# Linear attention and two mixtures in one kernel: expert passes forwards and backwards, another order of the first tile, and y copied by two engines

### What is the reference?

```python
# attention: 4 batches, 8 heads, 768 tokens, head size 48
f = 1.0 / (1.0 + np.exp(-f_logit))
for t in range(S):
    state = f[:, :, t, :, None] * state + np.einsum('bhd,bhe->bhde', k[:, :, t], v[:, :, t])
    y[:, :, t] = np.einsum('bhd,bhde->bhe', q[:, :, t], state)
x = y.transpose(0, 2, 1, 3).reshape(3072, 384)
# mixture of 4 experts, every token through every expert
p = probs / (probs.sum(-1, keepdims=True) + 1e-09)
for e in range(4):
    h = np.maximum(x @ w1[e], 0.0)            # 384 -> 1024
    out += p[:, e:e + 1] * (h @ w2[e])        # 1024 -> 384
# second mixture
a, b = out @ m2w1, out @ m2w2
result = (a * b @ w3) @ w_out
```

### What was edited?

The visits are put in another order. Before: experts 0 to 3 over tiles 0 and 1, then over tiles 2 to 5. After: expert 0 visits tile 0 alone, tile 1 is visited first by expert 1 and by expert 0 later, and passes run over the tiles alternately forwards and backwards, so that a tile is often followed by itself. x is split anew (`x_split`), and the sums stored and loaded, only where the tile changes (`CHANGED`, `LEFT`, `TAKEN_UP`). The numbers of products between attention pieces change. The planes of the next tile (f, q, k) are asked for between the levels of the tile before. In the first tile the diagonal sums, the preparation of tile 1, the splits of the first weights and the parts of w34 have other places in the order. Of the first tile's second half of y, ScalarE copies one part and VectorE two, and the DMAs are issued from two queues.

```diff
-    PIECES_AFTER = [{"level": 1, "selected": 3, "turn_k": 1, "update": 1, "state": 1, "diag": 2, "y": 2, "tile": 5}] * 2 + [
-        {"level": 3, "selected": 4, "turn_k": 4, "update": 3, "state": 3, "diag": 3, "y": 6, "tile": 6}] * (NT - 2)
+    PIECES_AFTER = [{"level": 3, "selected": 4, "turn_k": 3, "update": 3, "state": 3, "y": 3, "tile": 3}] * 2 + [
+        {"level": 3, "selected": 4, "turn_k": 3, "update": 3, "state": 3, "y": 4, "tile": 4}] * (NT - 2)
...
-    GROUPS = (range(0, 2), range(2, NT))
-    DIRECT = len(GROUPS[0])
-    PASSES = [(g, tiles) for tiles in GROUPS for g in range(E)] + [(E, range(NT))]
+    DIRECT = 2
+    LATER = range(DIRECT, NT)
+
+    PASSES = [(0, [0]), (1, [0, 1]), (2, [1, 0]), (3, [0, 1]), (0, [1, *LATER]),
+              (1, LATER[::-1]), (2, LATER), (3, LATER[::-1]), (E, range(NT))]
...
+    CHANGED = [u for u, (g, t) in enumerate(VISITS) if u == 0 or g == E or t != VISITS[u - 1][1]]
+    LEFT = [u for u in range(E * NT) if u + 1 in CHANGED]
+    TAKEN_UP = [u for u in ADDED if u in CHANGED]
...
+                if 0 < t < NT - 1:
+                    steps.append(("plane_load", t + 1, li % NHALF, (0, 2, 1)[li // NHALF]))
...
-                if t == 0 and p0 and li == NL - 1:
-                    steps.append(("prepare", 1, 0, PAIRS))
                 yield "selected"
             for h in halves_here:
                 steps.append(("turn_k", t, h))
-                if t == 0 and h == 0:
+                if p0 == 0 and h == halves_here[0]:
                     for c in (2, 3):
-                        steps.append(("diag_mult", t, c))
+                        if t == 0:
+                            steps.append(("diag_mult", t, c))
+                        steps.append(("diag_sum", t, c))
+                        if t + 1 < NT:
+                            steps.append(("diag_load", t + 1, c - 2))
...
-                if step == 14:
+                if step == 3:
                     steps.append(("probs_load",))
-                if step in (11, 13, 14, 16):
-                    steps.append(("half_split", 0, (11, 13, 14, 16).index(step)))
-                if step == 17:
+                if step in (11, 14):
+                    steps.append(("half_split", 0, (11, 14).index(step)))
+                if step == 12:
+                    steps.append(("probs_norm",))
+                if step == 16:
                     steps.append(("half_load", 1, 0))
+                run(att)
+                if step == 25:
+                    steps.append(("half_split", 0, 2))
+                    steps.append(("half_split", 0, 3))
                     steps.append(("half_load", 1, 1))
-                    steps.append(("probs_norm",))
-                run(att)
...
+                    if u + 1 == CHANGED[1] and ft == FT - 2:
+                        while ("y_out", 1, NHALF - 1) not in steps:
+                            run(att)
+                        steps.append(("x_split", 1, 0))
...
-                if ft == 4 and 0 < g < E:
+                if ft == 4 and u in TAKEN_UP:
                     steps.append(("x2_load", u))
...
+                            if u in TAKEN_UP:
+                                w.wait_ge(x2_loaded, 16 * (TAKEN_UP.index(u) + 1))
+                            elif u - 1 in BEGUN:
+                                w.wait_ge(*sums_taken(u - 1, m))
+                            else:
+                                w.wait_ge(summed, added_value(u - 1, m))
...
-                    for b, out_rows, rows in ((0, slice(0, ROWS), slice(0, ROWS)), (1, slice(0, D), slice(64, ROWS)),
-                                              (1, slice(64, ROWS), slice(0, D))):
+                    for b, out_rows, rows in (Y_COPIES[:1] if (t, h) == LAST_OF_FIRST else Y_COPIES):
...
+                    if (t, h) == LAST_OF_FIRST:
+                        w.wait_ge(y_copied[h], y_copied_value(t, h, 2))
+                        w.wait_ge(y_second_copied, 2)
+                        for to, rows, kt in y_pieces(h)[SYNC_PIECES:]:
+                            eng.dma_start(x_raw[to, kt, :], yT[h][rows[0], rows[1], :]).then_inc(y_landed[h], 16)
...
+                elif what == "y_out" and tuple(index) == LAST_OF_FIRST:
+                    t, h = index
+                    w.wait_ge(y_done[h], t + 1)
+                    for b, out_rows, rows in Y_COPIES[1:]:
+                        bank = banks[bank_of["y", t, h, b]]
+                        eng.tensor_copy(y_turned(h, out_rows, b),
+                                        bank[rows, :].rearrange("p (g n) -> p g n", n=HALF)).then_inc(y_second_copied, 1)
```

More of the change, by code:

```diff
@@ L62, in build @@
     Y_PIECES = 5
-    PIECES_AFTER = [{"level": 1, "selected": 3, "turn_k": 1, "update": 1, "state": 1, "diag": 2, "y": 2, "tile": 5}] * 2 + [
-        {"level": 3, "selected": 4, "turn_k": 4, "update": 3, "state": 3, "diag": 3, "y": 6, "tile": 6}] * (NT - 2)
+    PIECES_AFTER = [{"level": 3, "selected": 4, "turn_k": 3, "update": 3, "state": 3, "y": 3, "tile": 3}] * 2 + [
+        {"level": 3, "selected": 4, "turn_k": 3, "update": 3, "state": 3, "y": 4, "tile": 4}] * (NT - 2)
     STATE_PARTS = 4
     WARM = {0: 7, 2: 2}
-    W34_AFTER_PART = {3: 2, 4: 1, 5: 1, 6: 1, 7: 1, 8: 2, 9: 1, 10: 2, 11: 1, 12: 2, 13: 1, 14: 3, 15: 1, 16: 2, 17: 1, 18: 1, 19: 5, 20: 3}
-    GROUPS = (range(0, 2), range(2, NT))
-    DIRECT = len(GROUPS[0])
-    PASSES = [(g, tiles) for tiles in GROUPS for g in range(E)] + [(E, range(NT))]
+    W34_AFTER_PART = {3: 2, 4: 1, 5: 1, 6: 1, 7: 1, 8: 1, 9: 1, 10: 1, 11: 1, 12: 1, 13: 1, 14: 1, 15: 1, 16: 1, 17: 1, 19: 2, 21: 2, 22: 1, 23: 1, 24: 1, 25: 1, 26: 4}
+    DIRECT = 2
+    LATER = range(DIRECT, NT)
+    PASSES = [(0, [0]), (1, [0, 1]), (2, [1, 0]), (3, [0, 1]), (0, [1, *LATER]),
+              (1, LATER[::-1]), (2, LATER), (3, LATER[::-1]), (E, range(NT))]
     VISITS = [(g, t) for g, tiles in PASSES for t in tiles]
     PASS_OF = [i for i, (g, tiles) in enumerate(PASSES) for t in tiles]
-    BEGUN = [u for u, (g, t) in enumerate(VISITS) if g == 0]
-    ADDED = [u for u, (g, t) in enumerate(VISITS) if 0 < g < E]
+    BEGUN = [u for u, (g, t) in enumerate(VISITS) if t not in [tile for g, tile in VISITS[:u]]]
+    ADDED = [u for u, (g, t) in enumerate(VISITS) if g < E and u not in BEGUN]
+    CHANGED = [u for u, (g, t) in enumerate(VISITS) if u == 0 or g == E or t != VISITS[u - 1][1]]
+    LEFT = [u for u in range(E * NT) if u + 1 in CHANGED]
+    TAKEN_UP = [u for u in ADDED if u in CHANGED]
+    X_SECOND = CHANGED.index(E * NT)
     TILES = ((0, 0), (1, 1), (0, 1), (1, 0))
+    LAST_OF_FIRST, SYNC_PIECES = (0, NHALF - 1), 3
     with ExitStack() as ctx:
@@ L186, in unit_parts @@
                     yield "update"
[L187 to L191, removed]
             if cut_up:
-                yield "update"
+                steps.append(("diag_set", t, p0, p1))
+            yield "update"
             for part in range(STATE_PARTS):
                 steps.append(("state", t, p0, p1, part))
-                if cut_up:
+                if cut_up or part % 2:
                     yield "state"
[L198 to L201, removed]
+            if not cut_up:
+                steps.append(("diag_set", t, p0, p1))
+                if p0:
+                    steps.append(("prepare", 1, 0, PAIRS))
+                yield "diag"
             for h in halves_here:
@@ L204, in unit_parts @@
                 steps.append(("y_out", t, h))
+                if h == 0 and 0 < t < NT - 1:
+                    steps.append(("prepare", t + 1, 0, PAIRS))
                 if h == NHALF - 1:
@@ L209, in unit_parts @@
                         steps.append(("keep_state", t))
-                    if t + 2 < NT:
-                        loads.extend(("plane_load", t + 2, half, plane) for half in range(NHALF) for plane in range(3))
                 yield "tile" if h == NHALF - 1 else "y"
         def attention(steps):
-            later, loads, part = [], [], 0
+            later, part = [], 0
             for t in range(NT):
@@ L235, in attention @@
                         part += 1
-                        if t < DIRECT and did == "y":
+                        if t == 0 and did == "y":
                             later.append((part + 1, [("x_split", t, 0)]))
-                        elif t < DIRECT and did == "tile":
+                        elif t == 0 and did == "tile":
                             later.append((part, [("x_split", t, 1), ("x_split", t, 2)]))
@@ L289, in split_early, with reloaded @@
             def split_early(u):
-                return 1 < u < U_ALL - 1 and PASS_OF[u] != PASS_OF[u + 1]
+                return 1 < u and u + 1 in CHANGED and PASS_OF[u] != PASS_OF[u + 1]
+            def reloaded(u):
+                return u in CHANGED and CHANGED.index(u) >= DIRECT
             def reload(u):
                 g, t = VISITS[u]
-                while g == 0 and ("y_out", t, NHALF - 1) not in steps:
```

(96 more changed lines are left out.)

13 lines of the change are left out of this document (5 added, 8 removed).

### What does the profiler show before the change?

The page is one execution under the profiler, slowest core; times in us unless marked ns, Lnnn a source line. Parts: engine busy times, 40 slices in busy tenths (PEclk is TensorE's granted clock), DMA queues, the critical chain, the costliest instruction groups (busy, mean ns, idle before and its releaser), DMA issues.

```text
span 1312.3 us, 26266 instructions
## 1 busy us (share of the span) xinstructions
PE 1276.1 (97%) x11842; PEld 1034.8 (79%) x11842; DVE 521.1 (40%) x718; ACT 348.5 (27%) x583; POOL 296.8 (23%) x219
## 2 busy tenths in 40 slices
PE   9888899999989999999999999999999999999998
PEld 5566678878878787888888888888888888888887
DVE  5665465665545565422222322232222222222222
ACT  1422314314214323213211321132213222222221
POOL 2313024134143361002111321142314401001000
PEclk9988889999999999999999999999999999999999
DMA  9864334645436223212422342234423010010000
GB/s 293 233 209 133 98 118 153 195 133 187 148 97 220 100 105 106 81 56 70 163 81 81 103 154 80 81 113 145 128 81 113 32 48 24 24 49 24 24 25 24
DMA packets 60544, 142.18 MB, mean 108 GB/s; under 512 B 6096, under 2 KB 30800, under 8 KB 60432
## 3 DMA queue, kind: packets, MB, share of 16 engines
q1 hardware_dynamic: 60432, 140.50, 33.4%
HBM read 108.97 MB, written 29.93 MB: 106 GB/s over the span
## 4 chain that ended last, share of the span: by engine, by line
PE 92%; DVE 3%; issue 2%; DMA 1%; ACT 1%; SPq 0%; POOL 0%; DVEq 0%; POOLq 0%; ACTq 0%
PE acc L1016 13%; PE hps L1016 12%; PE acc L1018 12%; PE acc L1017 12%; PE hps L1017 12%; PE hps L1018 12%; PE ring L1040 5%; PE ring L1016 2%; PE ring L1018 2%; PE ring L1017 2%; PE acc L1113 2%; PE ring L1101 1%; PE acc L1181 1%; PE ring L1065 1%; PE ring L1087 1%
## 5 line engine op out<-in xcount | busy, mean ns | idle before, releaser
L976 DVE SCALAR_TENSOR_TENSOR h_lo<-hps,h_hi 128x512 fp32r<-128x512 f32 x192 | 132.7, 691 | 437.0 <-ACT h_hi L838 436.8
L1016 PE MATMUL hps<-x_hi,w_half_hi 128*128 128x512 f32 x720 | 286.1, 397 | 4.0 <-DVE x_lo L953 3.8
L1017 PE MATMUL hps<-x_lo,w_half_hi 128*128 128x512 f32 x720 | 282.2, 392 | 2.7 <-issue 2.7
L1018 PE MATMUL hps<-x_hi,w_half_lo 128*128 128x512 f32 x720 | 282.2, 392 | 0.0
L838 ACT ACTIVATE h_hi<-hps 128x512 fp32r<-128x512 f32 x192 | 114.9, 599 | 577.0 <-PE hps L1018 576.8
L1016 PE MATMUL acc<-h_hi,w_half_hi 128*128 128x512 f32 x576 | 230.0, 399 | 0.0
L1018 PE MATMUL acc<-h_hi,w_half_lo 128*128 128x512 f32 x576 | 227.0, 394 | 2.4 <-issue 2.4
L1017 PE MATMUL acc<-h_lo,w_half_hi 128*128 128x512 f32 x576 | 227.1, 394 | 0.0
L723 POOL TENSOR_TENSOR w_half_lo<-raw,w_half_hi 128x768 fp32r<-128x768 f32 x72 | 135.0, 1880 | 220.2 <-ACT w_half_hi L830 220.2
L1016 PEld LDWEIGHTS hps<-x_hi,w_half_hi 128*128 128x128 f32 x720 | 136.3, 189 | 34.0 <-DVE x_lo L953 4.7
L1018 PEld LDWEIGHTS hps<-x_hi,w_half_lo 128*128 128x128 f32 x720 | 136.2, 189 | 31.9 <-issue 2.9
(11 more groups left out here) (86 smaller groups left out, 1280.4 us busy)
## 6 DMA issues: line engine op xcount, KB each, us to landing
raw<-w SPq DMA_DIRECT2D x32, 768.0 KB, 5.8
x_dram<-x SPq DMA_DIRECT2D x24, 768.0 KB, 3.7
x_raw<-y_dram SPq DMA_DIRECT2D x22, 768.0 KB, 4.7
fqk<-att_in SPq DMA_DIRECT2D x36, 448.0 KB, 9.2
x<-x_dram SPq DMA_DIRECT2D x18, 768.0 KB, 5.7
p_bc<-probs_dram SPq DMA_DIRECT2D x24, 256.0 KB, 5.3
qn_sb<-qn_in SPq DMA_DIRECT2D x24, 192.0 KB, 3.4
kn_sb<-kn_in SPq DMA_DIRECT2D x24, 192.0 KB, 3.9
```

What stands on the lines that cost most here:

```text
L976: eng.scalar_tensor_tensor(lo[:, :], hps[s % 2][:, :], 0.0, hi[:, :].bitcast(F32), ALU.max, ALU.subtract).then_inc(h_lo_done, 1)
L1016: eng.matmul(bank, l_hi, r_hi, start=start, stop=False)
L1017: eng.matmul(bank, l_hi, r_lo, start=False, stop=False)
L1018: return eng.matmul(bank, l_lo, r_hi, start=False, stop=stop)
```

### What were the times without the change?

| what | before |
|---|---|
| median of three runs | 1313.44 us (1310.54 to 1314.09) |
| profiled execution, its own time | 1314.13 us |
| its span in the trace | 1312.3 us |
| TensorE busy | 1276.1 us, 97% of the span |
| VectorE, ScalarE, GpSimd busy | 521.1, 348.5, 296.8 us |
| mean granted TensorE clock | 0.987 |
| HBM read, written | 108.97 MB, 29.93 MB |

### What happened to the run time?

Faster: a run takes 0.58% less time than it did.

The changed kernel took 1305.69 us (median of nine runs, 1302.62 to 1309.79); the kernel before 1312.32 us (median of its nine). The ratio is 0.9942, with a 95% interval of 0.9923 to 0.9962: 0.6% faster, about 7 us. The profiled executions lie 11.2 us apart in their spans (1301.1 against 1312.3), since the one after is among the quicker of its kernel (its own time was 1303.20 us).

What follows compares the result with a forecast made beforehand. TensorE was taken to bound the kernel nearly everywhere. 10 us back between the first two tiles' hand-overs and about 2 us at the first made 1313.4 less 12, about 1301 us; range 1288 to 1313 us in 8 of 10 cases.

Steps and rivals of the forecast that it cites:

- the main term: Between the first and second tile's hand-overs, TensorE loses 17 to 18 us in chained waits; 10 us expected back.
- two others: The first hand-over, shortened by about 2 us, and later tiles, kept at about the old spacing.
- The low clock: The low clock starting at 93 us, after the first hand-over, was forecast to stay; no gain counted.
- The first hand-over: Tile 0's y into x: the split copy and two issuing queues shorten it by about 2 us.
- The strongest way to the other side: First pass: TensorE waits for weight splits, or earlier diagonal sums delay the first tile's state; 15 us lost (slower: 0.11).
- Later tiles: Attention pieces of the later tiles have about the old spacing; no gain or loss counted.
- Reloads of x and of sums: Where the tile stays the same, reloads of x fall away; they were hidden, so no gain counted.

### Why was the prediction right, and where its terms were wrong?

The forecast was 1301 us, from 12 us of gain; the kernel took 1305.69 us, inside the range, with about 7 us of gain. The direction and the main mechanism were right. That the sum came near is luck: the main term was about 10 us too low, and two others together about 12 us too high. A product below is one matmul of the mixtures; lost time is what TensorE spends idle or at a low clock, an estimate with every operation counted at its undisturbed duration, sure to 1 to 3 us.

- **Main cause, right in kind, half in size.** The forecast saw TensorE losing 18 us while tile 1's attention was pressed into one visit (one expert over one tile), and expected 10 back. Measured: between 94 and 230 us TensorE's lost time fell from 20.6 to 0.5 us, with 68 triples of products done from 93 to 157.5 us where 39 were, at a granted clock of 0.97 instead of 0.85. It takes both halves of the change, more products between tile 1's levels (the spacing) and a due date one visit later. With the old tight spacing under the new visit order the kernel took 1316.47 us, and 10.7 us of the 20.6 were still lost; with the new spacing under the old visit order it took 1316.31 us, and 24.8 us were lost. The kernel before, beside them, took 1313.9 us. So the later due date alone saves a third to a half of the lost time, the spacing alone none, and both together nearly all. The spacing lets VectorE's scaling and selecting (2.3 us and 1.3 to 2.5 us a level) run behind products; the later due date gives enough products for it.
- **The low clock was assumed to stay.** This is why the term was too small: between 94 and 230 us the idle time fell by 10.9 us, about the 10 forecast, and the other 9 of the 20 us are time at a low clock, which the forecast left as it was. Before, TensorE came into this stretch at a low clock after gaps (2.2 us idle between 86 and 94 us, granted clock 0.84) and kept falling back. Afterwards it comes in from w34 without a gap from 86 to 110 us, at full clock. To come in so is not enough: with the old tight spacing it did too, and the clock was 0.86 between 110 and 157.5 us, with 10 us idle there. The Trainium skill, page "TensorE: Matmul & The Clock Gate", section "What's actually happening", says that the throttled state is the default and activity releases it; the trace agrees: products of 0.23 us (2.4 GHz) follow the unbroken stretch, and products of 0.43 us (1.2 GHz) the 1.33 us gap at 114.36 us.
- **The first hand-over (y of tile 0 by DMA into x) gets 2 us shorter: wrong in sign.** Up to 94 us TensorE lost 6.6 us more than before, and the first product of the mixture starts at 94.30 us instead of 86.45. The split of the first third of x stood ahead of the second half's states in VectorE's order, and waited 9.85 us for a DMA and ScalarE's part of the split. With this split alone moved behind the states the kernel took 1297.14 us, 8.5 less. The two engines copying y, from which the 2 us came, change nothing that shows (1303.88 us without them): x is complete at 90.3 us, but TensorE is busy with w34 until 94.3 us. The step that failed was to subtract a shortened chain without asking whether TensorE waits at its end. The Trainium skill, page "Perfetto Trace Analysis", section "Per-engine timelines", calls VectorE a strict FIFO; the trace agrees, with 9.85 us of waiting ahead of states that run on at once when the split is moved.
- **The strongest way to the other side** named two things. That TensorE would wait for the splits of weights did not happen (0.2 us). That something earlier in VectorE's order would hold up the first tile's states did happen, but it was the split of x and not the diagonal sums, and it cost 7 to 9 us (by lost time and by the medians), not 15.
- **Later tiles: "about the old spacing" was wrong by 3.5 us.** By the numbers of the diff a tile has 74 groups of three products instead of 83, but above all the piece between the states and y is gone, and y now follows the last states by three groups of products, about 2 us. TensorE waited there 8.5 us. With six more groups put between, these waits were gone and the kernel took 1298.60 us, 7.1 less.
- **Reloads of x and of sums were hidden: right, as far as it shows.** There are 17 MB of traffic less, and equal times between 700 and 900 us. What they cost in the stretches with gaps was not tried alone.

What stays open: whether the gains of the moved split (8.5 us) and of the products ahead of y (7.1 us) add up was not tried. Nor was the rest of the first tile's new order: in its levels TensorE waits 4.5 us for issue, against 1.1 us before, and still 4.2 us with the split moved.

### What carries over to other kernels?

When work of a slower engine is woven into a full TensorE, two numbers must fit together: the products between two dependent pieces (they must cover the other engine's time for a piece) and the products left until the last piece is due; both together bought 20 us of TensorE's time here, the later due date alone 7 to 10 us, the wider spacing alone nothing. Check for each in-order engine what stands behind every instruction that waits for a DMA: one such wait, at the wrong place in the list, cost 7 to 9 us against the 20 won. And a shortened chain counts only where the busiest engine waits at its end.

### What did the runs show of the hardware?

Small VectorE operations with two inputs in SBUF were drawn out to the length of a GpSimd one beside them. The states' additions and multiplications take 0.36 us, but up to 1.9 us while GpSimd splits weights (three operations from 331.41 to 337.20 us). First VectorE's timeline of the changed kernel, then GpSimd's:

```profile
333.63 1.88 DVE L957 TENSOR_TENSOR states<-states,faded 112x192 f32<-112x192 f32 x1
335.54 1.88 DVE L954 TENSOR_TENSOR faded<-states,fqk 112x192 f32<-112x192 f32 x1
337.45 0.36 DVE L957 TENSOR_TENSOR states<-states,faded 112x192 f32<-112x192 f32 x1
```

```profile
331.41 5.79 POOL L767 TENSOR_TENSOR w_half_lo<-raw,w_half_hi 128x768 fp32r<-128x768 f32 x3
```

This lengthens the wait of y for the states: from 328.86 to 335.51 us four of them took 1.33 to 1.88 us each, with a split of h between (0.68 us, its usual length; one of its inputs is in PSUM), while GpSimd was busy without a break, first with sums, then with weights. The Trainium skill, page "SBUF — State Buffer", section "Who interferes with whom", says that a VectorE instruction with two SBUF inputs contends with a GpSimd one that reads SBUF, and calls the ports they share an exclusive lock. These rows agree: 1.88 us of the one beside 1.93 us of the other. No run here took the overlap away, so what it costs in all is not known. Nor is it known what held TensorE in the 7.2 us (five times, 3.2 us the longest) that the waits put down to issue, in the middle of levels; the kernel before had 6.8 us of the same, all of it behind the first tile.
